# Attention start and hand-over to the gated layer: k of pair 0 first, q of pair 0 in other banks, remainders one step later than the rounding

## The diff under test

The load of k and q of pair 0 is split, k first with a semaphore of its own. PE projects k of pair 0 first, then the mixed slab, then q, which goes to `num_ps` and not to `pair_ps`; DVE shifts in the same order. `make_wog` moves from ahead of step 0 to behind the kv sums of step 0, and ACT copies its result behind the kv copy. In the last steps ACT's roundings stay at the end of a step but the `w_val` slices are done in steps 13 and 14 (two each; before 13, 14 and two in 15). DVE's remainders stand at the end of a step, one step behind the rounding, and not at the head of the next step; the last two stand ahead of the last `normalise`, not behind it.

```diff
-        def splits():
-            return {9: [("x", 0)], 10: [("x", 1)], 11: [("x", 2)], 12: [("x", 3)], 13: [("w", 0)],
-                    14: [("w", 1)], 15: [("w", 2), ("w", 3)]}
+        def rounded_in():
+            return {9: [("x", 0)], 10: [("x", 1)], 11: [("x", 2)], 12: [("x", 3)],
+                    13: [("w", 0), ("w", 1)], 14: [("w", 2), ("w", 3)]}
+        def rests_in():
+            return {10: [("x", 0)], 11: [("x", 1)], 12: [("x", 2)], 13: [("x", 3)],
+                    14: [("w", 0), ("w", 1)], 15: [("w", 2), ("w", 3)]}
+        def place_of(n, j):
+            return (2, 1, 3)[j] if isinstance(n.loop, int) and n.k == 0 else j + 1
...
-            load_kq(Step(0, 0), 0, False)
+            sp.dma_start(kq_t[:, 0, 0, :], kq[0][:, 0:S]).then_inc(k0_in, 16)
+            sp.dma_start(kq_t[:, 0, 1, :], kq[0][:, S:2 * S]).then_inc(kq_in[0], 16)
...
-            def project(n, which):
+            def project(n, which, banks=pair_ps):
...
             def project_mixed(n):
-                if not (isinstance(n.loop, int) and n.k == 0):
+                if isinstance(n.loop, int) and n.k == 1:
+                    pe.wait_ge(shifted_ok, place_of(Step(0, 0), 0))
+                elif not (isinstance(n.loop, int) and n.k == 0):
...
             def project_k(n):
-                if not (isinstance(n.loop, int) and n.k == 0):
+                if isinstance(n.loop, int) and n.k == 1:
+                    pe.wait_ge(shifted_ok, place_of(Step(0, 0), 1))
+                elif not (isinstance(n.loop, int) and n.k == 0):
...
                 for f in range(2):
                     sum_kv(n, f)
+                if first:
+                    make_wog()
                 if left >= 1:
                     project_q(n + 1)
...
             pe.wait_ge(wphi_in, 16)
+            pe.wait_ge(k0_in, 16)
+            project_k(Step(0, 0))
             project_mixed(Step(0, 0))
-            project_k(Step(0, 0))
-            project_q(Step(0, 0))
+            project(Step(0, 0), 1, num_ps)
             project_mixed(Step(0, 1))
-            make_wog()
...
-            def step(n, last=False, between=()):           # ACT
+            def step(n, last=False):
...
+                read_kv(n)
                 if first:
                     act.wait_ge(wog_made, 1)
                     nc.scalar.copy(wogt[:], num_ps[:, 0, 0:P]).then_inc(wog_ok, 1)
-                read_kv(n)
...
-            shift(0, Step(0, 0))                           # DVE
             shift(1, Step(0, 0))
+            shift(0, Step(0, 0))
             shift(2, Step(0, 0))
             shift(0, Step(0, 1))
...
             for n in last_pairs():
-                for what, c in split_in.get(n.k - 1, []):
-                    rest_of_x(0, c) if what == "x" else rest_of_wval(c)
                 step(n, PAIRS - 1 - n.k)
+                for what, c in rests.get(n.k, []):
+                    rest_of_x(0, c) if what == "x" else rest_of_wval(c)
             normalise(Step(0, PAIRS - 1))
-            for what, c in split_in.get(PAIRS - 1, []):
-                rest_of_wval(c)
```

More of the change, by code:

```diff
@@ L1 @@
 from contextlib import ExitStack
-from functools import partial
 import concourse.bass as bass
@@ L213, in attention_moe_kernel @@
         wval_in = sem("wval_in")
+        k0_in = sem("k0_in")
         kq_in = [sem(f"kq_in{i}") for i in range(2)]
@@ L538, in project @@
                         rows = slice(h * HALF, (h + 1) * HALF)
-                        ins = nc.tensor.matmul(pair_ps[:, h, s * FEAT:(s + 1) * FEAT],
+                        ins = nc.tensor.matmul(banks[:, h, s * FEAT:(s + 1) * FEAT],
                                                kq_t[rows, n.k % 2, which, s * P:(s + 1) * P], wphi[rows, h, :],
@@ L853, in step @@
                     exp_k(n + 1)
-                for todo in between:
-                    todo()
             exp_k(Step(0, 0))
@@ L868, in round_wval @@
                 nc.scalar.copy(wval_hi[:, c, :], wval_sb[:, c, :]).then_inc(wv_hi, 1)
-            split_in = splits()
+            rounded = rounded_in()
             for n in last_pairs():
-                step(n, last=(n.k == PAIRS - 1),
-                     between=[partial(round_x, 0, c) if what == "x" else partial(round_wval, c)
-                              for what, c in split_in.get(n.k, [])])
+                step(n, last=(n.k == PAIRS - 1))
+                for what, c in rounded.get(n.k, []):
+                    round_x(0, c) if what == "x" else round_wval(c)
             def sigmoid(b):
@@ L973, in shift @@
             def shift(j, n):
-                src = mix_ps[:, 0:2 * FEAT] if j == 0 else pair_ps[:].rearrange("p a x -> p (a x)")
+                start = isinstance(n.loop, int) and n.k < 2
+                banks = num_ps if start and n.k == 0 and j == 2 else pair_ps
+                src = mix_ps[:, 0:2 * FEAT] if j == 0 else banks[:].rearrange("p a x -> p (a x)")
                 src = src.rearrange("p (s f) -> p s f", f=FEAT)
+                number = n.times(PROJ, place_of(n, j))
                 first = mixed_at(n)
@@ L979, in shift @@
                 w = 2 if j == 0 else MIX
-                dve.wait_ge(projected, n.times(PROJ, j + 1))
+                dve.wait_ge(projected, number)
                 nc.vector.tensor_reduce(absmax[:, at], src, AX.X, ALU.max, apply_absolute_value=True).then_inc(maxed, 1)
-                dve.wait_ge(maxed, n.times(PROJ, j + 1))
-                start = isinstance(n.loop, int) and n.k < 2
+                dve.wait_ge(maxed, number)
                 if j == 0 and not start:
@@ L1022, in step @@
                     shift(0, n + 2)
+            shift(1, Step(0, 0))
             shift(0, Step(0, 0))
-            shift(1, Step(0, 0))
             shift(2, Step(0, 0))
@@ L1044, in rest_of_wval @@
                 rest(wval_sb[:, c, :], wval_hi[:, c, :], wval_lo[:, c, :], wv_lo)
-            split_in = splits()
+            rests = rests_in()
             for n in last_pairs():
-                for what, c in split_in.get(n.k - 1, []):
+                step(n, PAIRS - 1 - n.k)
+                for what, c in rests.get(n.k, []):
                     rest_of_x(0, c) if what == "x" else rest_of_wval(c)
-                step(n, PAIRS - 1 - n.k)
             normalise(Step(0, PAIRS - 1))
-            for what, c in split_in.get(PAIRS - 1, []):
-                rest_of_wval(c)
             for b in range(B):
```

## The computation

```python
def phi(x):                                   # q, k: (4, 8, 576, 64); w_phi: (64, 128)
    proj = einsum('bhsd,df->bhsf', x, w_phi)
    proj = proj - max(abs(proj), axis=-1)
    return concatenate([exp(proj), exp(-proj)], axis=-1)
q_p, k_p = phi(q), phi(k)
kv  = einsum('bhsf,bhsd->bhfd', k_p, v);  z = sum(k_p, axis=2)
x   = (q_p @ kv) / (q_p @ z + 1e-6)           # attention
gate = sigmoid(causal 5-tap convolution of x along the sequence, per channel)
x   = (gate * (x @ w_val)) @ w_out            # gated layer
# router: argmax expert of x @ w_gate (or the previous token's, by x @ w_local),
# out[t] = p[e] * (relu(x[t] @ w1[e]) @ w2[e]) # 8 experts, 512 -> 1024 -> 512
```

## Baseline

| | before |
|---|---|
| time, median of 3 | 577.04 us |
| time of the profiled execution | 575.43 us |
| its span | 573.7 us |
| PE busy | 546.5 us (95%) |
| DVE, ACT, POOL busy | 309.8, 271.4, 216.3 us |
| attention: first matmul to last numerators | 5.34 to 165.84 us |
| gated layer's first matmul | 169.45 us |
| experts' first matmul | 290.45 us |

### Its profile

How to read it: one execution, slowest core, us unless ns; L and a number is a source line. 1 busy time by engine, 2 the same in 40 slices (tenths; PEclk the granted TensorE clock), 3 DMA queues, 4 the chain that set the end, 5 groups by cost and what they waited for, 6 DMA issues and landing times.

```text
span 573.7 us, 12935 instructions
## 1 busy us (share of the span) xinstructions
PE 546.5 (95%) x5252; PEld 466.6 (81%) x5252; DVE 309.8 (54%) x491; ACT 271.4 (47%) x464; POOL 216.3 (38%) x217
## 2 busy tenths in 40 slices
PE   4999999999969999999989999999999999999994
PEld 3898999888869996788878888888888888888883
DVE  3687877878845543673236665422566555632221
ACT  2566666676575422635254655322645556522221
POOL 2079999999999403356200010000101000000100
PEclk9999999999989999999999999999999999999998
DMA  8365647452400000049635666411366665311110
GB/s 303 94 210 174 194 165 225 140 182 67 174 1 1 1 1 1 0 116 311 203 109 201 201 222 207 177 37 40 124 220 213 225 221 167 121 45 37 53 38 22
DMA packets 30240, 75.22 MB, mean 131 GB/s; under 512 B 3183, under 2 KB 3439, under 8 KB 30192
## 3 DMA queue, kind: packets, MB, share of 16 engines
q1 hardware_dynamic: 23536, 58.78, 31.7%
q0 software_dynamic: 3200, 9.46, 4.2%
q10 hardware_dynamic: 3456, 6.32, 4.2%
HBM read 57.99 MB, written 17.61 MB: 132 GB/s over the span
## 4 chain that ended last, share of the span: by engine, by line
PE 85%; DVE 5%; ACT 4%; issue 2%; DMA 2%; POOL 0%; SPq 0%; POOLq 0%; DVEq 0%
PE turn L530 10%; PE turn L531 10%; PE turn L532 10%; PE num_ps L530 7%; PE num_ps L531 7%; PE num_ps L532 7%; PE pair_ps L539 4%; PE kv_ps L574 4%; PE num_ps L593 4%; PE pair_ps L740 3%; PE pair_ps L530 3%; PE pair_ps L532 3%; PE pair_ps L531 3%; ACT k_phi L829 2%; PE turn L733 2%
## 5 line engine op out<-in xcount | busy, mean ns | idle before, releaser
L481 POOL DMA_INDIRECT out_rows<-o_sb,meta_cur x22 | 25.3, 1152 | 260.1 <-DVE o_sb L1183 260.1
L455 POOL TENSOR_TENSOR gate<-gate,tap 128x576 f32<-128x576 f32 x64 | 92.0, 1438 | 5.3
L1174 DVE TENSOR_TENSOR h_t<-pair_ps,h_t 128x512 fp32r<-128x512 f32 x44 | 30.4, 692 | 112.3 <-ACT h_t L960 112.3
L1035 DVE TENSOR_TENSOR wts<-stage,wts 128x1024 fp32r<-128x1024 f32 x64 | 75.7, 1219 | 10.7 <-ACT wts L903 9.0
L530 PE MATMUL turn<-wts,h_t 128*128 128x512 f32 x176 | 73.3, 416 | 0.0
L530 PE MATMUL num_ps<-wts,y_t 128*128 128x512 f32 x176 | 71.7, 407 | 0.4 <-DVE y_t L1165 0.4
L903 ACT CAST wts<-stage 128x1024 fp32r<-128x1024 f32 x64 | 65.1, 1049 | 12.8 <-PE turn L532 11.0
L531 PE MATMUL turn<-wts,h_t 128*128 128x512 f32 x176 | 69.6, 396 | 0.0
L532 PE MATMUL turn<-wts,h_t 128*128 128x512 f32 x176 | 69.5, 395 | 0.0
L531 PE MATMUL num_ps<-wts,y_t 128*128 128x512 f32 x176 | 69.5, 395 | 0.0
L532 PE MATMUL num_ps<-wts,y_t 128*128 128x512 f32 x176 | 69.4, 395 | 0.0
(11 more groups left out here) (166 smaller groups left out, 1044.3 us busy)
## 6 DMA issues: line engine op xcount, KB each, us to landing
stage<-in_w SPq DMA_DIRECT2D x64, 512.0 KB
kq_t<-in_kq SPq DMA_DIRECT2D x16, 576.0 KB, 6.2
sorted_rows<-padrow SPq DMA_DIRECT2D x9, 771.0 KB, 5.8
ysl<-sorted_rows ACTq DMA_DIRECT2D x24, 257.0 KB, 2.7
v_sb<-in_v_aug SPq DMA_DIRECT2D x16, 325.0 KB, 3.3
wout_t<-in_w_out_t SPq DMA_DIRECT2D x1, 1024.0 KB, 7.6
wval_sb<-in_w_val SPq DMA_DIRECT2D x1, 1024.0 KB, 9.3
wout_sb<-in_w_out SPq DMA_DIRECT2D x1, 1024.0 KB, 8.1
```

The lines of the kernel that those rows point to most:

```text
L455: nc.gpsimd.tensor_tensor(g, g, tap[:, t % 2, :], ALU.add).then_inc(conv_step, 1)
L1035: nc.vector.tensor_tensor(lo, whole, hi.bitcast(F32), ALU.subtract).then_inc(signal, 1)
```

## Forecast, written ahead of the run

The prediction took PE, 95% busy, to bound the kernel, with all gain from its idle time: start 1.9, last steps 2.6 and hand-over 4.6 us sum to 9.1 us, giving 567.9 us, range 565.4 to 571.5 us.

## Measured

Run time went down by 2.4%.

The kernel after takes 563.15 us (median of 4, 562.55 to 563.88) and the one before, beside it, 576.75 us: ratio 0.9762, 95% interval 0.9743 to 0.9781, 13.6 us less. Two later comparisons on other chips gave 0.9776 (0.9757 to 0.9795) and 0.9776 (0.9753 to 0.9799). The prediction was 567.9 us with a range of 565.4 to 571.5 us: the direction was right, the gain half as large again as forecast.

What follows compares the result with a forecast made beforehand.

Steps and rivals of the forecast that it cites:

- a discount on the waits of the last steps: Last steps: PE's waits of 3.1 and 1.1 us mostly go, counted as about 2.6 us; a remainder takes 1.2 us.
- the price of the router product: Start: the router product, 1.87 us, filled a hole before and now stands on the path behind the kv sums.
- Start: Load and projections of pair 0: k about 0.8 us sooner, kv sums near 13.4 instead of 17.4 us; net about 1.9 us.
- Clock in the start: Start: gaps that keep PE's clock low longer could take 1 us of the gain.
- Last steps: Last attention steps: remainders moved into DVE's idle 1.1 us at a step's end remove most of PE's wait, about 2.6 us.
- Hand-over: Attention to gated layer: PE's 3.63 us wait goes, plus about 1.2 us of slow running; together 4.6 us.
- ACT's double rounding: Hand-over: two roundings ahead of ACT's last exponentials may cost 0.2 us.
- Later stages: After attention: PE's own work, POOL's convolution not awaited until the fourth quarter of x; the gain should last to the end.
- The other side: DVE falls behind with two remainders in one step, router product delays later pairs; ends at 578.5 us; chance of slower 0.02.

## Afterwards

### Why the prediction was wrong

The main cause of the gain is that TensorE, which is busy 95% of the kernel before, no longer waits for VectorE at three places, and runs at full clock behind the third. The last part of attention and the hand-over to the gated layer gave 9.6 us when changed alone (576.6 to 567.0 us), the start 4.3 us when changed alone (577.3 to 572.95 us). All three places were named with the right mechanism, and each term of the sum was too small: 1.9, 2.6 and 4.6 us, 9.1 us in all, against 12.6 to 13.6 us measured. The two steps that failed most are a discount on the waits of the last steps, and the price of the router product, read where TensorE ran at half clock. "Pairs of traces" below are two pairs of profiled executions of before and after.

- **Start, predicted 1.9 us, measured 3.1 and 3.3 us in the pairs of traces and 4.3 us in the time.** The prediction took 4.0 us for kv sums that start at 13.4 instead of 17.4 us, and took off 1.87 us for the router product, which "filled a hole before and now stands on the path". The 4.0 us were right (4.1 and 4.3 us measured). The step that failed is the 1.87 us: that is what the product took at its old place, at a granted clock of 0.50 to 0.55; behind the kv sums it takes 1.01 us. That is 0.9 us, and 0.2 us more were taken off without a row (4.0 less 1.87 is 2.1 us). That the product filled a hole was right in the main: in the kernel before the shift that the next projection waits for ends at 14.74 us and the product at about 15.1 us, and with the product sped up to 1.08 us by dummy matmuls a wait of 1.08 us for that shift stood behind it. The trace that the prediction read was also a good execution: its first numerators come at 22.47 us, those of three other traces with the same start at 23.7 to 24.1 us.
- **Clock in the start.** The prediction feared a loss of 1 us. Two executions of after do differ by 1.0 us in the start for that reason (first numerators at 19.39 and 20.39 us), but those of before differ as much, and the gain of each pair was over 3 us. Dummy matmuls in the start of before brought the product to 1.08 us but no time (ratio 1.0003). The other way round, with q back in the shared banks PE stood twice more, half pace lasted until 19 us, and the kernel took 569.3 us, about 5 us more than after: the separate banks for q are what makes the new order pay.
- **Last steps, predicted 2.6 us, measured 4.3 and 4.4 us in the pairs of traces.** The waits read from the kernel before were 3.1 and 1.1 us, 4.2 in all. The step that failed is the discount of 1.6 us for a remainder of 1.2 us that would not quite fit DVE's idle 1.1 us; by these two numbers 0.1 us a step should have been left, and no row had more. It fits: in a step without a remainder DVE is idle twice, 1.30 and 1.24 us. Of the two steps with two remainders, one has only a single pair left to shift and the other none. After, 0.4 us of these waits are left. With the remainders alone put back at the head of the steps, this part took 57.4 us as before, against 53.3 us: the whole term is their position.
- **Hand-over, predicted 4.6 us, measured 5.1 us in both pairs of traces** (3.7 us of wait and 1.4 us of clock). With the last two remainders put back behind the last normalise the kernel took 569.3 us. With the wait kept and 15 dummy matmuls in it, the kernel before took 575.3 instead of 577.1 us, and the gated layer was 1.4 us shorter: that is the clock's part alone. The wait was read off correctly, the clock's part was put 0.2 us too small, and the feared 0.2 us for ACT's double rounding is at most the 0.17 us that the last numerators' weights wait for ACT's copy of kv.
- **Later stages.** "The gain should last to the end" held: the experts' part is 283.2 us in both kernels. ACT's sigmoids and POOL's convolution took nothing back.
- **The other side** did not show: two remainders in one step fitted DVE, and the router product delayed no later pair.

In the first pair of traces the three places gave 1.2, 1.7 and 0.5 us more than forecast and 0.8 us was lost elsewhere, so 11.6 instead of 9.1 us; in the second pair 1.4, 1.8 and 0.5 us more and nothing lost, 12.9 us. The end of the range (565.4 us) stood for a gain of 11.6 us, and the median of after lies 2.3 us under it.

What stays open: which executions reach full pace early in the start, and so how much of 3.1 to 4.3 us a given run gets; where the last 0.7 us between the second pair of traces and the largest difference of medians (13.6 us) lie; and whether the separate load of k is worth anything in the time (564.35 us without it, 563.2 to 564.4 us with it).

### What to carry to other kernels

Price work that a change moves at the pace of its new place: here the same product cost 1.87 us at half clock and 1.01 us at full clock. The chain of waits alone does not say whether work on it covers a wait; look when the next instruction could have started without it. When TensorE sets the time, the waits listed for it in the steps concerned are the estimate; take off only what a row says will remain. In this kernel the optional work of a helper engine (splitting weights, rounding ahead) belonged at the end of its step, behind the shifts that TensorE waits for, and what the next stage needs ahead of what it doesn't. The gap of 3.6 us in TensorE's work at the hand-over was paid twice, as the wait and as half clock behind it (3.7 and 1.4 us); the gaps of up to 1.1 us in the last steps were not, the granted clock stayed at 1.00 there.

### What the runs showed of the hardware

- TensorE's pace in the first 18 us varies between executions of one kernel: the same 16 matmuls took 1.16 or 2.08 us in before, and a whole chain shifted by 1.2 us. The profile's granted clock does not always tell: in one trace of before it reads 1.00 up to 12 us and 0.50 to 0.55 until 15.5 us, in the other 1.00 from 10.9 to 18 us, where these 16 matmuls took 2.08 us. The first projection of k took 2.08 us in all five traces of the two kernels, and the column reads 1.00 over it each time. The Trainium skill, "TensorE: Matmul & The Clock Gate", "Part 1: The HAM clock gate", gives half clock as the state at the outset; the durations agree, the clock column does not.
- Dummy matmuls from 1.6 us on did not speed up the first projection (2.08 us). From 7.4 us on the pace was full, but so it was, or nearly, in two traces without them (16 matmuls in 1.25 and 1.32 us), so an effect of the dummies isn't shown.
- In one trace a wait of 3.2 us at the hand-over was followed by 3.1 us at clock 0.50 and another 4.7 us at 0.70 on average, 2.6 us in all, where the kernel before paid 1.4 us after a wait of 3.6 us in both of its traces. Why is open.
- TensorE stands 0.7 to 1.3 us without a releaser inside the kv sums at the loop's entry, and in most traces 0.4 to 0.7 us at its exit. Written out, the loop has no such gap at its entry and others of 0.6 and 1.1 us elsewhere, for the same time (563.68 us). The Trainium skill, "Runtime: NRT & Kernel Launch", "Instruction fetch mechanics", says that a taken branch can force a fetch; the runs show that without the branch the stalls do not go, and none shows that they are fetches.
